# Attention with a routed MLP: the half-filled last tile of each head goes to 64 stationary columns

### What is the reference?

```python
def _attn_ref(q, k, v):              # (4, 8, 576, 64) each
    scores = np.matmul(q, k.transpose(0, 1, 3, 2)) / np.sqrt(64)
    mask = (pos[:, None] // 64) >= (pos[None, :] // 64)
    scores = np.where(mask, scores, -1000000000.0)
    scores = scores - np.max(scores, axis=-1, keepdims=True)
    attn = np.exp(scores)
    attn = attn / (np.sum(attn, axis=-1, keepdims=True) + 1e-09)
    return np.matmul(attn, v)

x = attn_out.transpose(0, 2, 1, 3).reshape(2304, 512)
logits = x @ w_gate                  # 8 experts
noisy_logits = logits + np.log1p(np.exp(x @ w_noise)) * noise
...                                  # two experts a token, then x @ w_in, hard swish, @ w_out
```

### What was edited?

In the last tile, `outputs` loads 64 stationary columns of the exponentials instead of 128 (from the third head on, earlier heads still fill all rows of the result) and streams 96 columns instead of 128; the last block of keys gives its 64 rows alone. `scores` loads 64 stationary columns for the last block of keys (from the fourth head on). `v_gates` loads 64 stationary columns for the last tile and streams 32 instead of 128 (from the second pair on). The number and the order of the matmuls stay.

```diff
@@ v_gates
                 for t in range(NT):
-                    last = t_.matmul(flat[:, VG_AT + t * 2 * G2:VG_AT + t * 2 * G2 + WN],
-                                     v_tr[pair % 2][:, t * P:(t + 1) * P], gates[:, pair % DC, :],
-                                     start=True, stop=True)
+                    m, n = (P, WN) if t < FULL or pair == 0 else (BLK, 2 * G2)
+                    at = VG_AT + t * 2 * G2
+                    last = t_.matmul(flat[0:m, at:at + n], v_tr[pair % 2][:, t * P:t * P + m],
+                                     gates[:, pair % DC, 0:n], start=True, stop=True)
@@ scores
                     for c, q0, q1 in ST_PIECES[n]:
                         at = ex_at(c, q0)
-                        view, keys = st_view(h, n, at, at + q1 - q0), slice(c * P, (c + 1) * P)
+                        m = P if c < FULL or h < 3 else BLK
+                        view, keys = st_view(h, n, at, at + q1 - q0)[0:m], slice(c * P, c * P + m)
@@ outputs
+                    m, n = (P, WN) if t < FULL else (P if h < 2 else BLK, ON)
                     for c in range(t + 1):
-                        at, v_at = ex_at(c, t * P), (i * NT + c) * ON
-                        last = t_.matmul(bank[:, O_BANK + i, t * ON:t * ON + WN], ex[h % 2][:, at:at + P],
-                                         v_all[pair % 2][:, v_at:v_at + WN], start=c == 0, stop=c == t)
+                        at, v_at, keys = ex_at(c, t * P), (i * NT + c) * ON, P if c < FULL else BLK
+                        last = t_.matmul(bank[0:m, O_BANK + i, t * ON:t * ON + n], ex[h % 2][0:keys, at:at + m],
+                                         v_all[pair % 2][0:keys, v_at:v_at + n], start=c == 0, stop=c == t)
```

### What did one profiled run look like?

The page is one execution under the profiler, slowest core; times in us unless marked ns, Lnnn a source line. Parts: engine busy times, 40 slices in busy tenths (PEclk is TensorE's granted clock), DMA queues, the critical chain, the costliest instruction groups (busy, mean ns, idle before and its releaser), DMA issues.

```text
span 1138.2 us, 18246 instructions
## 1 busy us (share of the span) xinstructions
PE 1115.3 (98%) x6632; PEld 1025.8 (90%) x6633; DVE 500.1 (44%) x1038; ACT 408.9 (36%) x762; POOL 252.7 (22%) x326
## 2 busy tenths in 40 slices
PE   5999999999999999999999999999999999999998
PEld 5999999999889898989998999899999999999997
DVE  6556565768334343434343433544333333333222
ACT  5555555534223332323332333333223222222222
POOL 8566567721110101010101012510010100100000
PEclk9999999999999999999999999999999999999999
DMA  8888777534534343534343735511101110100000
GB/s 191 208 230 191 186 167 165 125 119 147 175 131 167 113 174 104 174 111 166 120 166 120 164 123 150 204 55 38 48 19 47 38 47 18 37 28 0 28 1 28
DMA packets 88703, 128.62 MB, mean 113 GB/s; under 512 B 33532, under 2 KB 43004, under 8 KB 88640
## 3 DMA queue, kind: packets, MB, share of 16 engines
q1 hardware_dynamic: 76128, 96.06, 29.5%
q0 software_dynamic: 7280, 21.77, 6.5%
q10 hardware_dynamic: 5232, 9.96, 3.0%
HBM read 87.52 MB, written 31.06 MB: 104 GB/s over the span
## 4 chain that ended last, share of the span: by engine, by line
PE 96%; DVE 3%; ACT 1%; issue 1%; DVEq 0%; ACTq 0%
PE bank L1551 25%; PE bank L1553 24%; PE bank L1552 24%; PE bank L1669 9%; PE bank L1585 3%; PE bank L1651 2%; PE bank L1650 2%; PE bank L1715 2%; PE bank L1598 2%; PE bank L1630 1%; PE bank L1847 1%; DVE negmax L1129 1%; PE bank L1618 0%; DVE k_aux L1089 0%; ACT xth L933 0%
## 5 line engine op out<-in xcount | busy, mean ns | idle before, releaser
L1522 DVE SCALAR_TENSOR_TENSOR gg<-tt,bank 128x384 f32<-128x384 f32 x96 | 53.2, 554 | 198.6 <-ACT tt L1059 198.6
L1059 ACT ACTIVATE tt<-bank 128x384 f32<-128x384 f32 x96 | 47.2, 492 | 229.1 <-PE bank L1553 227.5
L1669 PE MATMUL bank<-v_aug,ex 128*128 128x128 f32 x960 | 129.3, 277 | 0.0
L1669 PEld LDWEIGHTS bank<-v_aug,ex 128*128 128x128 f32 x960 | 121.8, 192 | 2.3
L1129 DVE TENSOR_REDUCE negmax<-bank 128x1 fp32r<-128x576 f32 (+4 forms) x160 | 83.5, 540 | 82.3 <-PE bank L1585 79.5
L773 POOL DMA_INDIRECT xg<-x_rows,idx x37 | 35.2, 952 | 321.7 <-DVE xtl L1392 313.1
L892 ACT ACTIVATE ex<-bank 128x448 f32<-128x448 f32 (+2 forms) x128 | 61.0, 502 | 84.9 <-PE bank L1651 84.9
L1398 DVE SCALAR_TENSOR_TENSOR ht1l<-bank,ht1h 128x384 fp32r<-128x384 f32 (+1 forms) x64 | 31.4, 490 | 119.5 <-ACT ht1h L937 119.4
L1398 DVE SCALAR_TENSOR_TENSOR ht0l<-bank,ht0h 128x384 fp32r<-128x384 f32 (+1 forms) x64 | 31.4, 490 | 111.9 <-ACT ht0h L937 109.7
L937 ACT ACTIVATE ht1h<-bank 128x384 fp32r<-128x384 f32 (+1 forms) x64 | 28.0, 438 | 145.5 <-PE bank L1553 145.5
L1551 PE MATMUL bank<-xth,wa 128*128 128x256 f32 (+1 forms) x252 | 78.2, 310 | 1.6 <-issue 1.1
(11 more groups left out here) (234 smaller groups left out, 2918.1 us busy)
## 6 DMA issues: line engine op xcount, KB each, us to landing
stage<-in_moe_w SPq DMA_DIRECT2D x64, 512.0 KB, 3.9
y_slots<-gb SPq DMA_DIRECT2D x42, 256.0 KB, 3.8
k_raw<-in_k_t SPq DMA_DIRECT2D x30, 288.0 KB, 5.2
y_slots<-ybuf ACTq DMA_DIRECT2D x15, 512.0 KB, 3.6
v_tr<-in_v_t SPq DMA_DIRECT2D x16, 288.0 KB, 5.2
q_raw<-in_q_t SPq DMA_DIRECT2D x15, 288.0 KB, 4.1
k_aux<-k_hl SPq DMA_DIRECT2D x30, 144.0 KB, 2.9
q_lh<-q_aux SPq DMA_DIRECT2D x30, 144.0 KB, 3.4
```

Source lines behind the costliest of these rows:

```text
L1059: a.activation(tt[:], bank[:, 3 + f % 4, 0:T2], ACT.Relu, bias=0.5, scale=1.0 / 6.0).then_inc(relu_ready, 1)
L1522: d.scalar_tensor_tensor(out=gg[f % 2][:], in0=tt[:], scalar=1.0, in1=bank[:, 3 + f % 4, 0:T2], op0=ALU.min, op1=ALU.mult).then_inc(g_read ...
L1669: last = t_.matmul(bank[:, O_BANK + i, t * ON:t * ON + WN], ex[h % 2][:, at:at + P], v_all[pair % 2][:, v_at:v_at + WN], start=c == 0, sto ...
```

### How fast was the old version?

| | before |
|---|---|
| time, median of 3 runs | 1139.2 us (1138.42 to 1141.24) |
| profiled execution, its own time | 1140.0 us |
| its span | 1138.2 us |
| TensorE matmul (PE) busy | 1115.3 us, 98% of the span |
| TensorE weight load (PEld) busy | 1025.8 us, 90% |
| VectorE (DVE) / ScalarE (ACT) / GpSimd (POOL) busy | 500.1 / 408.9 / 252.7 us |
| granted TensorE clock, mean | 1.0 of full speed |

### Faster or slower?

Slower: a run takes 0.53% more time than it did.

The changed kernel takes 1145.7 us (median of five runs, 1144.74 to 1146.09) against 1139.2: a ratio of 1.0053, 95% interval 1.004 to 1.0066. It is slower by 6.5 us. The profiled execution has a span of 1144.0 us, against 1138.2.

The account below looks back on a forecast made before the run. TensorE was taken to bound the attention stage. About 10 us from outputs and 2 to 3 from scores and gates, 13 in all, less about 2 for waits, gave 1139 - 11 = 1128 us, range 1121 to 1147.

Parts of the forecast that it names:

- the rival: Attention: five shape changes a head each expose a weight load, 13 to 25 us back, middle 1145 us; slower: 0.33.
- The pace: Last output tile: ten narrower passes at 0.08 us each, saving 0.34 us a head, about 10 us over 30 heads.
- the reading drawn from them: Short attention matmuls: weight load sets their pace more than the stream, so fewer stationary columns gain time; no separate size.
- the scores' and gates' passes: Two score passes a head, two gate passes a pair: perhaps 0.03 to 0.05 us saved each, 2 to 3 us in all.
- longer waits for the row maxima: Heads where row maxima already end last: shorter output tile covers less VectorE work, giving back about 2 us.
- The waits of TensorE: First 420 us of the trace: TensorE waits for others only some 14 us, mostly once at the start.

### Why was the prediction wrong?

**Main cause.** The kernel became 6.5 us slower because the next weight load is no longer hidden by the running matmul where the matmuls go from wide tiles (96 rows or more, 128 columns) into a float32 tile of 64 rows or columns, from 128x64 on to 64x64, or back to wide ones. Each such place is called a change of shape here. The change puts three of them into each head's output tile (to 128x64, to 64x64, and back) and two into each pair's gates. With 66 rows and columns in these two places, the same code and nearly the same work, the kernel took 1136.3 us instead of 1145.7, and the loads were prefetched again. A change of shape costs 0.13 to 0.17 us. From the last score pass ahead of the output tile to the max-row passes behind it, it took 1.69 us with three changes and 1.24 with none (0.15 each); with the rows alone at 64, and so two changes, 0.33 us more than before; from the gates' first pass to the next score pass 1.44 with two and 1.18 with 66 columns; and scores put to float32 took 0.32 us more with 64 columns, two changes, than with 66.

**The step that failed.** The prediction took the price of going in and out of the narrow shape as a rival to its own forecast and gave a slower kernel a third; its sum had no term for it, and came to 1128 us, with 1145 us named for the rival. In each head the missing term is about 3 x 0.15 = 0.45 us, and for each pair 2 x 0.13 = 0.26 us in the gates: 30 x 0.45 + 15 x 0.26 = 17 us, more than the 10.6 that the narrow tiles gain (30 x 0.28 in outputs, 15 x 0.05 in gates, 29 x 0.05 in scores).

**The pace came out, in part by luck.** The forecast was that ten passes of the output tile go from about 0.11 to 0.08 us each. With 66 columns they do start 0.08 us apart, and the tile with its neighbours is 0.28 us a head shorter than before; 0.34 had been forecast. But the 0.08 was read from the max-row passes, whose operands are float32r (their four matmuls a head are recorded as four passes, where float32 would have eight), and the reading drawn from them, that the weight load sets the pace more than the stream does, doesn't hold in float32. With 128 columns loaded and 96 streamed the passes started 0.11 us apart; with 66 loaded and 128 streamed, in the scores put to float32, also 0.11; with 66 and 96, 0.08. Either one at 128 keeps the old pace, and only the two cuts together gain. That the change cut the stream of outputs as well was no part of the prediction's reason.

**The scores were counted in wrongly.** The prediction's rival let five changes of shape fall on a head; outputs have three and gates one (two a pair), so that the scores must be among them. The trace shows none there: both loads of 64 columns start as early as before, and the scores end 0.05 us sooner. These matmuls are float32r. Put to float32 with 64 columns, the kernel took 1154.3 us, with 66 columns 1145.3. That the rival's 1145 us lies so close to the 1145.7 measured is partly luck too: four changes a head instead of five, at 0.13 to 0.17 us each where it had 0.08 to 0.16.

**Smaller terms.** The prediction put the scores' and gates' passes at 2 to 3 us in all; at its own 0.03 to 0.05 us each, 58 and 30 of them make 2.6 to 4.4. It took 2 us off for longer waits for the row maxima; where the passes were quicker, with 66 columns, these waits were 4.6 us against 4.5 before, so that this term was not there. The waits of TensorE that it put at 14 us in 420 are 16.5 in the trace, 13.7 of them in the attention.

**The terms, added up.** From the timelines, outputs cost 30 x 0.17 = 5.1 us, the first two heads (64 rows only) 2 x 0.3 = 0.6, the gates 15 x 0.21 = 3.2, and the scores give back 29 x 0.05 = 1.5: 7.4 us. Two waits behind output tiles, 2.0 us together, are gone in the changed kernel, which came later; that leaves 5.4. In the profiled executions the attention ended 5.0 us later (252.1 us against 247.1) and the span is 5.8 longer; the medians lie 6.5 apart. What adds the rest behind the attention was not followed. Taken alone, the columns of outputs cost 0.9 us (1140.1, within the interval of no change), the rows 8.7 (1147.9), and the gates 2.2 (1141.4). The columns alone break even, as two changes of shape cost as much as ten quicker passes gain; the matmul of 64 rows adds a third.

**Beside a rule.** The Trainium skill, page "TensorEngine Tiling (Array Packing)", section "Key Properties", says that changing the tiling mode drains TensorE; its section "Available Configurations" lists 128x64 and 64x64 as modes of their own. The traces agree for float32, in that at 64 columns or rows the next load starts only with its own matmul, 0.20 us after the start of the 128-column matmul before it instead of 0.11. For float32r they show no such hole: the scores went to 64 columns and back with their loads as early as before, and there the measurement decides.

**What stays open.** That the array is really cut in another shape is a reading: the records hold rows and columns, not the mode. No run tells why float32r is spared; whether the loader or the array waits is not to be seen in these records either. Of the narrow sizes only 64 and 66 were measured.

### What carries over to other kernels?

Before cutting a half-filled float32 tile down to 64 rows or columns, count how often the matmuls would go in and out of that shape: here each time cost about 0.15 us, and it took some five quicker passes to earn one back. Cut the stream along with the load: for short float32 passes neither alone gained anything here. Two rows and columns more than 64 gave the quicker passes without the price (1136.3 us against 1145.7). Look for it in the timeline: a weight load that starts in the same instant as its own matmul, where its neighbours start ahead.

### What was not expected of the hardware?

With 66 rows and columns in outputs and gates the attention ended 11.0 us earlier than before, and the kernel only 2.9 us (by the medians). TensorE then waited 4.1 us for gathered rows, in gaps of 1.9, 1.0 and 1.2 us, and after these gaps the granted clock was 0.50 (1.2 GHz) from 242 to 247 us, where the kernel before had 1.0: eight matmuls took 2.90 us instead of 1.63. In the two executions of that kernel with a mean clock of 1.000 it took 1132.2 and 1133.1 us, in the five with less 1135.9 to 1138.3. A stage that ends early can so lose twice at the hand-over, by the wait itself and by the clock after it.
